# Both chunks of the first output projection as rounded products, in two of every four slots

## The diff under test

From slot 28 on, slots 0 and 1 of every four send both chunks through rounded products: the even chunk's float32 `matmul` goes, three rounded ones come, and the roundings, the copy and the adding DMA each cover 960 columns in place of 480. Slots 2 and 3 of every four stay as they were. Slots 12 to 19 become plain: two float32 products. The even chunks' weights are split in slots 7 to 9. To find room, several tiles share memory with others, and the load of `w_out2` waits for the last use of the scratch that it covers.

```diff
-PLAIN = 12
+PLAIN = 20
+BOTH = (0, 1)
+SINGLES = [b for b in range(G_BUFS) if b not in BOTH]
+PAIR_FROM = 28
+EVEN_SPLIT_SLOT = 7
...
+        def split_of(first, j, lag):
+            gb = (j - lag) % G_BUFS
+            if gb not in BOTH:
+                return g_neg[:, SINGLES.index(gb)], g_lo[:, SINGLES.index(gb)], 1
+            c0 = 0 if first - lag >= PAIR_FROM else 1
+            return pair_neg[:, BOTH.index(gb), c0:2], pair_lo[:, BOTH.index(gb), c0:2], c0
...
+            sp.wait_ge(aw_ready, 4)
             sp.dma_start(wout2_sb[:], w_out2.rearrange("p (c d) -> p c d", c=CHUNKS)).then_inc(wout2_landed, 16)
...
-                    sp.dma_start(g_lo[:, gb, :].bitcast(F32), ubuf[:, (j - LAG_NEG) % U_BUFS, 1, :]).then_inc(g_copied[gb], 16)
+                    sp.dma_start(low.bitcast(F32), ubuf[:, (j - LAG_NEG) % U_BUFS, c0:2, :]).then_inc(g_copied[gb], 16)
...
-                    nc.tensor.matmul(x, wout1_sb[:, 2 * po, :], u[:, 0, :], start=(po == 0), stop=False)
+                    neg, low, c0 = split_of(first, j, LAG_OUT1)
+                    if c0 == 1 or not is_split(first, LAG_OUT1):
+                        nc.tensor.matmul(x, wout1_sb[:, 2 * po, :], u[:, 0, :], start=(po == 0), stop=False)
                     if is_split(first, LAG_OUT1):
+                        c1 = 1 - c0
                         pe.wait_ge(*neg_made(tile, j, LAG_OUT1))
-                        nc.tensor.matmul(x, wout1_neg_hi[:, po, :], g_neg[:, gb, :], start=False, stop=False)
-                        nc.tensor.matmul(x, wout1_neg_lo[:, po, :], g_neg[:, gb, :], start=False, stop=False)
+                        if c0 == 0:
+                            block, side = po // G_BUFS, BOTH.index(gb)
+                            nc.tensor.matmul(x, even_neg_hi[:, block, side, :], neg[:, 0, :], start=(po == 0), stop=False)
+                            nc.tensor.matmul(x, even_neg_lo[:, block, side, :], neg[:, 0, :], start=False, stop=False)
+                        nc.tensor.matmul(x, wout1_neg_hi[:, po, :], neg[:, c1, :], start=False, stop=False)
+                        nc.tensor.matmul(x, wout1_neg_lo[:, po, :], neg[:, c1, :], start=False, stop=False)
                         pe.wait_ge(glo_ready[gb], ring_count(tile, j, LAG_OUT1))
-                        nc.tensor.matmul(x, wout1_hi[:, po, :], g_lo[:, gb, :],
+                        if c0 == 0:
+                            nc.tensor.matmul(x, even_hi[:, block, side, :], low[:, 0, :], start=False, stop=False)
+                        nc.tensor.matmul(x, wout1_hi[:, po, :], low[:, c1, :],
                                          start=False, stop=(po == PAIRS - 1)).then_inc(out1_done, 1)
...
-                    nc.scalar.activation(g_neg[:, (j - LAG_NEG) % G_BUFS, :], ubuf[:, (j - LAG_NEG) % U_BUFS, 1, :], ACT.Copy,
+                    nc.scalar.activation(neg, ubuf[:, (j - LAG_NEG) % U_BUFS, c0:2, :], ACT.Copy,
                                          scale=-1.0).then_inc(gneg_ready[1], 1)
...
-                    nc.vector.tensor_scalar(g_neg[:, gb, :], ubuf[:, (j - LAG_NEG) % U_BUFS, 1, :], -1.0, None,
+                    nc.vector.tensor_scalar(neg, ubuf[:, (j - LAG_NEG) % U_BUFS, c0:2, :], -1.0, None,
                                             ALU.mult).then_inc(gneg_ready[0], 1)
...
-                    nc.gpsimd.dma_start(g_lo[:, gb, :].bitcast(F32), g_neg[:, gb, :].bitcast(F32),
+                    nc.gpsimd.dma_start(low.bitcast(F32), neg.bitcast(F32),
                                         accum_op=ALU.add).then_inc(glo_ready[gb], 16)
```

More of the change, by code:

```diff
@@ L129, in build @@
         q_scored = score_space[0:BLK, 0:(TILES - 1) * TB, :]
-        part_max = sb("part_max", [STACK, KCHUNKS])
         ag_max = sb("ag_max", [STACK, 1])
[L132 to L135, removed]
         den = sb("den", [STACK, 1])
-        av_sb = sb("av_sb", [STACK, D])
-        fold = sb("fold", [128, N_AG])
-        av_cols = sb("av_cols", [D, 2, LO_ROW])
+        wout2_sb = sb("wout2_sb", [128, CHUNKS, D])
+        scratch = wout2_sb[:].rearrange("p c d -> p (c d)")
+        exp_part = scratch[0:PB, 0:EC * N_AG].rearrange("p (j a) -> p j a", a=N_AG)
+        at_scratch = EC * N_AG
+        max_row = scratch[0:PB, at_scratch:at_scratch + N_AG]
+        exp_sum = scratch[0:PB, at_scratch + N_AG:at_scratch + 2 * N_AG]
+        fold = scratch[:, at_scratch + 2 * N_AG:at_scratch + 3 * N_AG]
+        at_scratch += 3 * N_AG
+        max_diag = scratch[0:STACK, at_scratch:at_scratch + STACK]
+        part_max = scratch[0:STACK, at_scratch + STACK:at_scratch + STACK + KCHUNKS]
+        at_scratch += STACK + KCHUNKS
+        av_sb = scratch[0:STACK, at_scratch:at_scratch + D]
+        av_cols = scratch[0:D, at_scratch + D:at_scratch + D + 2 * LO_ROW].rearrange("p (h a) -> p h a", h=2)
+        q_first = scratch[0:D, at_scratch + D + 2 * LO_ROW:at_scratch + D + 2 * LO_ROW + TILE]
         avT = av_cols[:].rearrange("p h a -> p (h a)")[:, 0:STACK]
@@ L150, in build @@
         wout1_neg_lo = sb("wout1_neg_lo", [128, PAIRS, D], F32R)
-        g_neg = sb("g_neg", [128, G_BUFS, TILE], F32R)
-        g_lo = sb("g_lo", [128, G_BUFS, TILE], F32R)
-        wout2_sb = sb("wout2_sb", [128, CHUNKS, D])
+        even_hi = sb("even_hi", [128, PAIRS // G_BUFS, len(BOTH), D], F32R)
+        even_neg_hi = sb("even_neg_hi", [128, PAIRS // G_BUFS, len(BOTH), D], F32R)
+        even_neg_lo = sb("even_neg_lo", [128, PAIRS // G_BUFS, len(BOTH), D], F32R)
+        pair_neg = sb("pair_neg", [128, len(BOTH), 2, TILE], F32R)
+        pair_lo = sb("pair_lo", [128, len(BOTH), 2, TILE], F32R)
+        g_neg = sb("g_neg", [128, len(SINGLES), 1, TILE], F32R)
+        g_lo = sb("g_lo", [128, len(SINGLES), 1, TILE], F32R)
         coef_row = sb("coef_row", [1, 8])
@@ L158, in build @@
         bias2 = sb("bias2", [128, 1])
-        q_first = sb("q_first", [D, TILE])
         q_ring = rbuf.rearrange("p r c n -> p r (c n)")
@@ L167, in build @@
         q_att = sb("q_att", [STACK, 2, TILE], F32R)
-        x1 = sb("x1", [D, TILE])
+        x1 = w_in1_sb[:, 0:TILE]
         x1_hi = sb("x1_hi", [D, 2, TILE], F32R)
         x1_lo = sb("x1_lo", [D, 2, TILE], F32R)
-        y_out = sb("y_out", [D, 2, TILE])
+        y_out = w_in1_sb[:, TILE:3 * TILE].rearrange("p (r n) -> p r n", r=2)
         hid1 = ctx.enter_context(nc.psum_tensor("hid1", [128, 2, 2, BANK], F32))
@@ L223, in build @@
         glo_ready = [sem(f"glo_ready{i}") for i in range(G_BUFS)]
+        even_hi_ready, even_neg_hi_ready, even_neg_lo_ready = sem("even_hi_ready"), sem("even_neg_hi_ready"), sem("even_neg_lo_ready")
         wout1_hi_ready, wout1_neg_hi_ready, wout1_neg_lo_ready = sem("wout1_hi_ready"), sem("wout1_neg_hi_ready"), sem("wout1_neg_lo_ready")
@@ L260, in build @@
         wout1_odd = wout1_sb[:].rearrange("p (o two) d -> p o two d", two=2)[:, :, 1, :]
+        wout1_even = wout1_sb[:].rearrange("p (o s two) d -> p o s two d", s=G_BUFS, two=2)[:, :, BOTH[0]:BOTH[-1] + 1, 0, :]
+        def split_of(first, j, lag):
[4 more added lines that the diff above has]
+            return pair_neg[:, BOTH.index(gb), c0:2], pair_lo[:, BOTH.index(gb), c0:2], c0
         def ring_count(tile, j, lag):
@@ L359, in slot @@
                     gb = (j - LAG_NEG) % G_BUFS
+                    neg, low, c0 = split_of(first, j, LAG_NEG)
                     product = counted(at(1 - LAG_NEG))
@@ L516, in slot @@
                         pe.wait_ge(wout1_neg_lo_ready, 1)
+                        pe.wait_ge(even_hi_ready, 1)
+                        pe.wait_ge(even_neg_hi_ready, 1)
+                        pe.wait_ge(even_neg_lo_ready, 1)
                     if po == 0 and first - LAG_OUT1 >= PAIRS:
@@ L672, in slot @@
                     act.wait_ge(out1_done, at(1 - LAG_OUT1))
+                    if first < BODY:
+                        act.wait_ge(aw_ready, 4)
                     if first >= LAG_OUT1 + PAIRS:
                         act.wait_ge(x1_lo_ready, tile(LAG_OUT1, 0))
-                    nc.scalar.activation(x1[:], acc1[:, 0:TILE], ACT.Copy).then_inc(x1_ready, 1)
+                    nc.scalar.activation(x1, acc1[:, 0:TILE], ACT.Copy).then_inc(x1_ready, 1)
                     nc.scalar.activation(x1_hi[:, par, :], acc1[:, 0:TILE], ACT.Copy).then_inc(x1_hi_ready, 1)
@@ L706, in slot @@
                     nc.scalar.activation(wout1_hi[:], wout1_odd, ACT.Copy).then_inc(wout1_hi_ready, 1)
+                if first == EVEN_SPLIT_SLOT:
+                    nc.scalar.activation(even_hi[:], wout1_even, ACT.Copy).then_inc(even_hi_ready, 1)
+                if first == EVEN_SPLIT_SLOT + 2:
+                    act.wait_ge(even_hi_ready, 1)
+                    nc.scalar.activation(even_neg_hi[:], even_hi[:].bitcast(F32), ACT.Copy, scale=-1.0).then_inc(even_neg_hi_ready, 1)
                 if first == W1_SPLIT_SLOT + 2:
@@ L929, in slot @@
                     nc.gpsimd.tensor_tensor(wout1_neg_lo[:], wout1_hi[:].bitcast(F32), wout1_odd, ALU.subtract).then_inc(wout1_neg_lo_ready, 1)
```

(7 more changed lines are left out.)

## What the kernel has to compute

```python
x = softmax(q @ agents.T) @ (softmax(agents @ k.T) @ v)       # 12480 x 128
h = x @ w_in1                                                 # 12480 x 2048
g = (a0 + a1*h + a2*h**2 + a3*h**3) / (1 + |b0|*|h| + |b1|*h**2 + 1e-6)
x1 = g @ w_out1                                               # 12480 x 128: the first projection
r = maximum(x1 @ w_in2, 0)
out = (s * r * r + b) @ w_out2
```

## Baseline

| What | Value |
|---|---|
| Time, median of 3 runs | 1198.93 us (1197.92 to 1201.09) |
| Profiled execution: time, span | 1196.5 us, 1194.7 us |
| Mean granted TensorE clock | 0.996 of full speed |
| TensorE products busy | 1180.0 us (99%) |
| VectorE, ScalarE, GpSimd busy | 1060.4 us (89%), 1081.1 us (90%), 656.8 us (55%) |
| Queue q0 (GpSimd's DMAs, 196 adding ones): its packets | 48.18 MB, 23.8% of 16 engines' span |
| Queue q1 (all others, 196 copies among them): its packets | 78.00 MB, 17.2% of 16 engines' span |
| VectorE line 836 (-hi(g), 128x480), from 300 to 1100 us | x75, mean 459 ns, 34.4 us in all |
| ScalarE line 683 (-hi(g), 128x480), from 300 to 1100 us | x75, mean 619 ns, 46.5 us in all |

### Its profile

One profiled execution on the slowest core, in us unless ns is written; L12 is line 12 of the kernel. 1 busy time (PEld: TensorE's weight loads), 2 busy tenths in 40 slices (PEclk: granted clock), 3 DMA queues, 4 the chain that ended last, 5 costly groups with the idle time before them and its releaser, 6 DMA issues.

```text
span 1194.7 us, 16181 instructions
## 1 busy us (share of the span) xinstructions
PE 1180.0 (99%) x4621; PEld 806.0 (67%) x4621; DVE 1060.4 (89%) x1130; ACT 1081.1 (90%) x1325; POOL 656.8 (55%) x497
## 2 busy tenths in 40 slices
PE   8899999999999999999999999999999999999998
PEld 3776666666666666666666666666666666666665
DVE  3799999999999999999999999999999999999940
ACT  4599999999999999999999999999999999999963
POOL 0121566556656655665665665566466566656565
PEclk9989999999999999999999999999999999999999
DMA  9830344344343443433434434444344343344330
GB/s 373 309 96 9 96 103 99 92 108 100 91 104 94 98 101 96 107 89 100 99 95 103 99 95 103 97 100 95 96 105 96 93 107 91 99 102 101 95 83 16
DMA packets 65347, 126.51 MB, mean 106 GB/s; under 512 B 7400, under 2 KB 61480, under 8 KB 63400
## 3 DMA queue, kind: packets, MB, share of 16 engines
q0 software_dynamic: 28224, 48.18, 23.8%
q1 hardware_dynamic: 37096, 78.00, 17.2%
HBM read 23.42 MB, written 6.39 MB: 25 GB/s over the span
## 4 chain that ended last, share of the span: by engine, by line
PE 93%; DVE 2%; ACT 2%; DMA 2%; issue 1%; SPq 0%; DVEq 0%
PE acc L583 28%; PE acc L520 14%; PE hid L556 8%; PE hid L555 8%; PE hid L557 7%; PE hid L501 7%; PE hid L502 7%; PE acc L526 4%; PE acc L524 4%; PE acc L523 4%; DMA work<-kT 1%; PE hid L396 1%; DVE work L843 1%; DVE work L857 1%; DMA work<-v 1%
## 5 line engine op out<-in xcount | busy, mean ns | idle before, releaser
L919 POOL TENSOR_TENSOR work<-work 128x960 f32<-128x960 f32 x208 | 370.9, 1783 | 291.1 <-DVE g_neg L836 154.5
L583 PE MATMUL acc<-work,wout_sb 128*128 128x480 f32 x832 | 368.4, 566 | 0.1
L875 DVE SCALAR_TENSOR_TENSOR work<-work,coef 128x960 f32<-128x960 f32 x208 | 252.5, 1214 | 18.8 <-ACT work L696 18.8
L843 DVE TENSOR_TENSOR work<-work,hid 128x960 f32<-128x960 f32 x208 | 238.9, 1148 | 33.9 <-ACT work L666 31.0
L857 DVE SCALAR_TENSOR_TENSOR work<-work,coef_den 128x960 f32<-128x960 f32 x208 | 260.3, 1251 | 0.0
L848 DVE SCALAR_TENSOR_TENSOR work<-work,coef,hid 128x960 f32<-128x960 f32 x208 | 252.3, 1213 | 6.5
L693 ACT ACTIVATE work<-hid 128x960 f32<-128x960 f32 x208 | 205.4, 987 | 44.8 <-PE hid L557 44.7
L936 POOL DMA_DIRECT2D g_lo<-g_neg x196 | 171.9, 877 | 129.8 <-DMA g_lo<-work 113.0
L583 PEld LDWEIGHTS acc<-work,wout_sb 128*128 128x128 f32 x832 | 157.0, 189 | 102.6 <-issue 89.5
L501 PE MATMUL hid<-q_att,aw_hi 113*128 113x480 f32 x416 | 224.4, 539 | 1.8 <-DVE work L848 1.7
L666 ACT ACTIVATE work<-hid,coef 128x960 f32<-128x960 f32 x208 | 225.2, 1082 | 0.0
(11 more groups left out here) (109 smaller groups left out, 1166.2 us busy)
## 6 DMA issues: line engine op xcount, KB each, us to landing
g_lo<-work SPq DMA_DIRECT2D x196, 240.0 KB, 2.2
g_lo<-g_neg POOLq DMA_DIRECT2D x196, 240.0 KB, 3.3
outT<-y_out SPq DMA_DIRECT2D x26, 240.0 KB, 2.0
work<-v SPq DMA_DIRECT2D x6, 1024.0 KB, 7.8
work<-qT SPq DMA_DIRECT2D x12, 480.0 KB, 3.8
work<-kT SPq DMA_DIRECT2D x5, 1024.0 KB, 7.2
w_in_sb<-w_in SPq DMA_DIRECT2D x2, 1024.0 KB, 10.9
wout_sb<-w_out SPq DMA_DIRECT2D x2, 1024.0 KB, 11.2
```

The source lines that it names most:

```text
L583: mm = nc.tensor.matmul(acc2[:, 0:TILE], wout2_sb[:, 2 * po + c, :], rbuf[:, (j - LAG_OUT2) % R_BUFS, c, :], start=(po == 0 and c == 0), s ...
L843: nc.vector.tensor_tensor(u, u, h, ALU.mult).then_inc(v_ready, 1)
L875: nc.vector.scalar_tensor_tensor(out=u, in0=u, scalar=A0, in1=q, op0=ALU.add, op1=ALU.mult).then_inc(g_ready, 1)
L919: nc.gpsimd.tensor_tensor(r, r, r, ALU.mult).then_inc(sq_ready, 1)
```

## Timing with the edit

New time over old: 1.0265, so slower.

The changed kernel takes 1229.8 us (median of 4 runs, 1229.56 to 1231.77) beside 1198.51 us of the kernel before on the same chip: ratio 1.0265, 95% interval [1.0253, 1.0277]. It is 31.3 us slower. The forecast was 1188.5 us, with 1205 as its upper bound.

The account below looks back on a forecast made before the run. TensorE was taken to bound the main stage: 14 us saved in 90 slots, less 1.2 us given back, net 12.7, with small waits taking part of it. Forecast 1188.5 us, range 1184 to 1205.

Parts of the forecast that it names:

- The saving on TensorE: Main stage: three rounded products take 0.65 us against 0.805 for one float32; 90 slots save 14 us, net 12.7.
- the slack of lo(g): Between lo(g)'s landing and the product needing it: 2.7 us before, about 0.1 to 0.5 after, so small waits likely.
- the strongest way to slower: lo(g) lands 0.6 us late once every four slots: 45 waits cost 27 us, about 1213 us; slower overall had chance 0.20.
- its own extra packets: In lo(g)'s chain, the doubled copy's packets need about 0.65 us more.
- The adding DMA's growth: In lo(g)'s chain, the doubled adding DMA's packets need 1.45 us more, beyond 3.3 us to land before.
- it still fits: Wider roundings add 0.8 us per tile each on VectorE and ScalarE; ScalarE idles 2.2, under 1 us to spare.
- the slots made plain: Slots 12 to 19 give back 8 x 0.155 = 1.2 us of the saving.

## Looking back

### Why the prediction was wrong

**The main cause.** The change made TensorE's work shorter, as forecast, and put two longer paths in its place. The wide DMAs bring lo(g) too late, and ScalarE's wide rounding brings the once-a-tile work of the next tile too late. Each alone ends above the old period, so neither can be seen by taking away the other. With the copies and adding DMAs of the wide slots (those with both chunks) put back to 240 KB the kernel took 1210.1 us in place of 1229.8, with their roundings put back to 480 columns 1226.6, with both 1183.7, beside some 1198 before. These three leave out parts of the even chunk's g, so they price the parts and are no kernels to use.

**The saving on TensorE was right.** It was forecast as 0.155 us for each changed chunk, 12.7 us net over the whole kernel. The kernel that kept only the new products beside the old DMAs and roundings was 13.8 us faster than before, and its wide slots took 5.08 to 5.10 us in place of 5.24 to 5.27.

**The step that failed first: the slack of lo(g).** The forecast left 0.1 to 0.5 us between the landing of lo(g) and the product that needs it, and called the waits that might follow small; it named late landing, at 1213 us, as the strongest way to slower. That rival was right in kind: it had 1.2 us of waits per tile, and about 1.5 came, but it had neither the second limit nor the loss at the kernel's ends. The forecast charged the wide copy with its own extra packets, 0.65 us. For the first wide slot that was right: from g to the issue of the adding DMA, 2.92 us became 3.47. In the second it became 4.71: its copy starts while the first slot's wide adding DMA is still moving (issued at 602.96, landed about 607.4, the copy issued at 604.89), and that was not in the sum. With the wide slots placed apart it was 3.7 in one and 4.0 in the other. The adding DMA's growth was put too high: 3.3 us became 4.4, not 4.75. The result is a wait of about 1.0 us in the second wide slot of a tile and of about 0.5 in the fourth, against 0.62 us saved per tile. With the wide slots placed apart, the waits for lo(g) fell from 32.9 to 17.5 us in 800 and did not go, so about half of these waits came with the meeting of two wide slots, and the other half stayed with the doubled size. That kernel took 1216.9 us; it also moved ScalarE's wide rounding to VectorE, so its time does not price the meeting by itself. The Trainium skill, page "DMA: Bandwidth & Descriptors", section "Issuing engines are not separate DMA queues", says that DMAs of different engines run on the same 16 DMA engines and interleave. The traces agree: copies of unchanged size took 3.2 us to land in place of 2.2.

**The step that failed second: "it still fits".** The forecast added up busy time, found that 0.8 us per tile more of ScalarE fits into its 2.2 us of idle time, and took it as free. With the wide DMAs taken out and the roundings left wide, ScalarE was busy 764 of 800 us, so it did fit, and yet the kernel took 1210.1 us. With ScalarE's rounding narrowed as well it took 1185.9, so the 0.4 us, twice per tile, cost 24 us. VectorE's wide rounding, also put at 0.4 us, took 0.66 us in place of 0.41, and the run could not tell its cost from nothing. What counted was what stands behind that rounding on ScalarE's queue, in the one slot of a tile in which GpSimd also works on the attention weights and on `x_lo`. The traces of these two kernels, with ScalarE's rounding wide and narrow, show it (medians of 19 tiles, from the moment g is ready). GpSimd issued the adding DMA after 2.85 us in both, so the wide rounding did not hold GpSimd up. ScalarE's reciprocal, which VectorE needs for its next g, ended after 3.76 us in place of 3.36. VectorE therefore began that g at 3.79 us in place of 3.66, and there it met GpSimd's work: this instruction took 1.56 us in place of 1.19, and the rounding behind it 1.31 in place of 0.60. VectorE's next instruction began at 6.62 us in place of 5.40, and of these 1.22 us only 0.13 are the late start. The attention weights of the next tile then came late: TensorE's weight loads waited about 0.9 us for them in every tile, and TensorE stood still for 11 of 800 us, where with ScalarE narrow it never did. In the changed kernel GpSimd is late as well, since it gets the late copy: it issued the adding DMA 4.4 us after g in this slot (2.8 before), its work met the rounding itself, and that took about 2.1 us in nearly every tile, in place of 0.60 before. The Trainium skill, page "SBUF — State Buffer", section "SBUF: two separate sides", says that GpSimd and some forms of VectorE's instructions exclude each other at a shared port for a whole instruction. The traces agree: in every tile in which VectorE's rounding was slowed, it ended some 0.27 us after a GpSimd instruction had ended, behind `x_lo` where it took 1.31 or 2.1 us and behind the work on the attention weights where it took 0.60. Why it came behind `x_lo` in the changed kernel, though it had started 0.3 us ahead of it, they leave open.

**Why the two hide each other.** With the roundings narrow and the DMAs wide, the wait for the attention weights fell from 15.0 to 1.9 us in 800, and the time from 1229.8 to 1226.6 us: lo(g) held the loop by itself. With one slot more for lo(g) no product waited for it, and the kernel still took 1215.6 us, with TensorE's loads waiting for ScalarE.

**What stays open.** That ScalarE's 24 us come mostly from the meeting of GpSimd and VectorE is read from the times of two traces; no run moved GpSimd's work alone. With one slot more for lo(g), the stretch behind the start of slot 207 took 61.8 us (55.6 before, 60.0 with the changed kernel); what the longer lag costs in the kernel before is not known. Of the 2.8 us lost before slot 28, the slots made plain account for 1.2 as forecast (eight slots took 43.7 us in place of 42.5); the rest was not taken apart. The 4.3 us lost behind the start of slot 207 are gone in the kernel that kept only the new products (55.3 us there).

### What to carry to other kernels

Slack of a chain that crosses several engines and DMAs must be summed with its neighbours in it: a transfer that grows will still be moving when the next slot's begins, and the second one pays. Where TensorE, VectorE and ScalarE are all some 95% busy, a longer instruction is not paid out of idle time; read what its engine's queue, and the engine that waits for it, do next, above all work that comes once per tile. When one limit is taken away and the time falls only in part, take away the suspects together: here two limits, each above the old time, hid the 13.8 us that the products save.

### What the runs showed of the hardware

An adding DMA from SBUF to SBUF landed 3.3 us after issue at 240 KB and 4.4 us at 480 KB, so 240 KB more cost 1.1 us. VectorE's rounding of 128x480 took 0.41 us alone, 1.3 us where GpSimd's `x_lo` was already running, and 2.1 us where GpSimd's work on the attention weights was running and `x_lo` started 0.3 us after the rounding; in both it ended 0.27 us after `x_lo`. The same rounding at 128x960, away from GpSimd's work, took 0.66 us.
